# Attention steps in front of the first layer: 35 instead of 22, with another order beside it

### Which function is being tuned?

```python
scores = (q @ k.T) / 8                     # heads 0..3: 0 <= i-j < 32
attn = softmax(where(mask, scores, -1e9))  # heads 4..7: i >= j, i % 32 == j % 32
x = (attn @ v)  as 2304 tokens x 512
xn = x / sqrt(mean(x * x) + 1e-6) * rms_g
g = xn @ w_gate                            # 512 -> 1536
y = (g * sigmoid(g) * (xn @ w_val)) @ w_out
out = relu(y @ w_in) ** 2 @ w_out2         # 512 -> 2048 -> 512
```

### What was edited?

The prologue has 35 steps, so that 13 remain beside the first layer, and the normalizations of batches 0 and 1 both stand in the prologue. Beside the chunks, VectorE adds the first two output tiles before it touches the gate, the scaling and the split of a batch are dealt out over steps 8, 9 and 10 (in the prologue they stay at 8 and 9), and on TensorE the spread stands behind the value products, its second half behind the last down products. The late chunks take VectorE's new order too. The first 192 columns of the first queries and keys are transfers of their own, and one zeroing of the keys' buffer moves from VectorE to GpSimd. The loops over early blocks are unrolled, and the two banks of the value products change places.

```diff
+FIRST = 2 * LQ
-R_SSQ, R_SPREAD, R_SCALE, R_LOW = 6, 7, 8, 9
-R_READY = 10
+R_SSQ, R_SPREAD, R_SCALE, R_LOW, R_LAST = 6, 7, 8, 9, 10
+R_READY = 2 * GROUPS - 1
 PROLOGUE = GROUPS + R_READY
@@ sync
-            for u in range(2):
-                load_qk(u, u)
-                sp.dma_start(v_sb[:, u, :], v_local[u]).then_inc(v_in[u], 16)
+            begin, rest = slice(0, FIRST), slice(FIRST, S)
+            sp.dma_start(q_sb[:, 0, begin], qT[0, :, begin]).then_inc(first_in, 16)
+            sp.dma_start(k_sb[0:D, 0, 0, begin], kT[0, 0:D, begin]).then_inc(first_in, 16)
+            sp.dma_start(k_sb[D:P, 0, 1, begin], kT[0, D:P, begin]).then_inc(first_in, 16)
...
+            load_qk(1, 1)
-            for t in range(GROUPS + GPU, PROLOGUE + 1, GPU):
+            for t in range(GROUPS + GPU, PROLOGUE + 1):
                 load_units(*divmod(t, GROUPS))
-            with sp.Fori(1, B - 1) as b:
+            for b in range(1, B):
                 early_block(b)
@@ gpsimd
+            nc.gpsimd.memset(k_sb[0:D, :, 1, :], 0.0).then_inc(zeroed, 1)
             nc.gpsimd.memset(zero[:, :], 0.0).then_inc(zero_set, 1)
-                if s == R_SCALE and not start:
+                if s == low and not start:
                     low_of_batch(batch - 1)
@@ tensor
-                    last = nc.tensor.matmul(o_ps[s % ring][0:g.nq, m * VW:(m + 1) * VW],
+                    last = nc.tensor.matmul(o_ps[(s + 1) % ring][0:g.nq, m * VW:(m + 1) * VW],
+                value(n, slot, j)
                 if s == R_SPREAD:
                     wait_stored(batch, s, drain)
                     spread_half(batch, 0, xT_ps)
-                value(n, slot, j)
+                if i:
+                    down(n - 1, before, before, n - 1, (2, 3), EARLY_BANKS)
                 if s == R_SPREAD:
                     pe.wait_ge(spread_copied, 2 * batch - 1)
                     spread_half(batch, 1, xT_ps)
-                if i:
-                    down(n - 1, before, before, n - 1, (2, 3), EARLY_BANKS)
                 attention_step(batch, s, 1, drain)
-            with pe.Fori(1, B - 1) as b:
+            for b in range(1, B - 1):
@@ scalar
                 activate(n, slot, gate_ps, ACT.Tanh)
+                if s in (R_LOW, R_LAST):
+                    high_of_batch(batch - 1, range(*HALVES[s - R_LOW]))
...
-                if s == R_SCALE:
-                    high_of_batch(batch - 1)
@@ vector, early_chunk
-                norm_step(batch - 1, s)
-                double_silu(n, slot)
                 if i:
                     add_tiles(KC * (n - 1), before, (0, 1), EARLY_BANKS, fresh=i == 1)
+                double_silu(n, slot)
+                if s in (R_SCALE, R_LOW):
+                    scale_batch(batch - 1, range(*HALVES[s - R_SCALE]))
+                if s == R_LAST:
+                    low_of_batch(batch - 1)
@@ vector, late_chunk
-                double_silu(n, i % 2, width)
                 if width == BLK:
                     add_tiles(KC * (n - 1), before, (0, 1), LATE_BANKS, width_before, fresh)
+                double_silu(n, i % 2, width)
```

More of the change, by code:

```diff
@@ L211, in build @@
         masks_in = sem("masks_in")
+        first_in = sem("first_in")
         strided_in = sem("strided_in")
@@ L298, in beside @@
         def beside(b, i):
[L300 to L303, removed]
+            later, s = divmod(PROLOGUE - GROUPS + i, GROUPS)
+            if b + later > B:
+                return B, GROUPS - 1, True
+            return b + later, s, b + later >= B
         @block.sync
@@ L339, in load_part1 @@
                     sp.dma_start(raw_w[:, i, :], weights1[part, i]).then_inc(w_in[i], 16)
-            for u in range(2):
-                load_qk(u, u)
-                sp.dma_start(v_sb[:, u, :], v_local[u]).then_inc(v_in[u], 16)
+            begin, rest = slice(0, FIRST), slice(FIRST, S)
+            sp.dma_start(q_sb[:, 0, begin], qT[0, :, begin]).then_inc(first_in, 16)
+            sp.dma_start(k_sb[0:D, 0, 0, begin], kT[0, 0:D, begin]).then_inc(first_in, 16)
+            sp.dma_start(k_sb[D:P, 0, 1, begin], kT[0, D:P, begin]).then_inc(first_in, 16)
+            sp.dma_start(q_sb[:, 0, rest], qT[0, :, rest]).then_inc(q_in[0], 16)
+            sp.dma_start(k_sb[0:D, 0, 0, rest], kT[0, 0:D, rest]).then_inc(k_in[0], 16)
+            sp.dma_start(k_sb[D:P, 0, 1, rest], kT[0, D:P, rest]).then_inc(k_in[0], 16)
+            sp.dma_start(v_sb[:, 0, :], v_local[0]).then_inc(v_in[0], 16)
+            load_qk(1, 1)
+            sp.dma_start(v_sb[:, 1, :], v_local[1]).then_inc(v_in[1], 16)
             load_part1(0, 0, first=True)
@@ L360, in early_block @@
                     load_part1((i + 3) % PARTS1, PARTS1 * (b - 1) + i + 3)
-            with sp.Fori(1, B - 1) as b:
+            for b in range(1, B):
                 early_block(b)
-            early_block(B - 1)
             with sp.Fori(3, PARTS1) as part:
@@ L454, in low_of_batch, with attention_step @@
                                             x_hi[:, k, bass.ds(b * S, S)].bitcast(F32), ALU.subtract).then_inc(x_ready[0], 1)
-            def attention_step(batch, s, drain=False):
+            def attention_step(batch, s, drain=False, low=R_LOW):
                 start = isinstance(batch, int) and batch == 0
@@ L472, in _ @@
             for t in range(PROLOGUE):
-                attention_step(*divmod(t, GROUPS))
+                attention_step(*divmod(t, GROUPS), low=R_SCALE)
                 part, i = divmod(t - W_STEP, W_EVERY)
@@ L488, in _ @@
             early_chunk(1, 0)
-            with pool.Fori(1, B - 1) as b:
+            for b in range(1, B - 1):
                 for i in range(1, PARTS1 + 1):
@@ L513, in scores @@
                 g, n = GROUP[s], GROUPS * batch + s
-                if g.i == 0:
+                begins = isinstance(batch, int) and batch == 0 and g.u == 0
+                if begins and g.i == 0:
+                    pe.wait_ge(first_in, 48)
+                if g.i == (1 if begins else 0):
                     arrivals = 2 * batch + g.u // 2 + 1
@@ L890, in high_operand, with high_of_batch @@
                                      ACT.Copy).then_inc(op_hi_done, 1)
-            def high_of_batch(b):
-                for k in range(KC):
+            def high_of_batch(b, tiles):
+                for k in tiles:
                     act.wait_ge(normed, KC * b + k + 1)
@@ L905, in _ @@
                 if batch and s == R_SCALE:
-                    high_of_batch(batch - 1)
+                    high_of_batch(batch - 1, range(KC))
                 attention_step(batch, s, 2)
@@ L950, in _ @@
             early_chunk(1, 0)
-            with act.Fori(1, B - 1) as b:
+            for b in range(1, B - 1):
                 for i in range(1, PARTS1 + 1):
@@ L1022, in divide_by_sum @@
                 g = GROUP[s]
-                o = o_ps[s % ring][0:g.nq, 0:g.nb * VW].rearrange("p (b v) -> p b v", v=VW)
+                o = o_ps[(s + 1) % ring][0:g.nq, 0:g.nb * VW].rearrange("p (b v) -> p b v", v=VW)
                 dve.wait_ge(o_done, n + 1)
@@ L1036, in divide_by_sum, with scale_batch, low_of_batch @@
                                         ALU.mult).then_inc(o_normed, 1)
[L1038 to L1050, removed]
+            def scale_batch(b, tiles):
+                dve.wait_ge(spread_copied, 2 * b + 2)
+                for k in tiles:
+                    x = acc[:, k, bass.ds(b * S, S)]
+                    nc.vector.scalar_tensor_tensor(out=x, in0=x, scalar=gam[:, k:k + 1], in1=rinv_all[:, :],
+                                                   op0=ALU.mult, op1=ALU.mult).then_inc(normed, 1)
+            def low_of_batch(b):
+                for k in range(*HALVES[1]):
+                    dve.wait_ge(x_hi_done, KC * b + k + 1)
+                    nc.vector.tensor_tensor(x_lo[:, k, bass.ds(b * S, S)], acc[:, k, bass.ds(b * S, S)],
+                                            x_hi[:, k, bass.ds(b * S, S)].bitcast(F32),
+                                            ALU.subtract).then_inc(x_ready[1], 1)
             def mean_square(b, bank):
@@ L1134, in _ @@
             nc.vector.memset(k_sb[D:P, :, 0, :], 0.0).then_inc(zeroed, 1)
-            nc.vector.memset(k_sb[0:D, :, 1, :], 0.0).then_inc(zeroed, 1)
             nc.vector.memset(ones[:, :], 1.0).then_inc(ones_set, 1)
@@ L1141, in _ @@
                 batch, s = divmod(t, GROUPS)
-                if batch:
-                    norm_step(batch - 1, s)
+                if batch and s == R_SCALE:
+                    scale_batch(batch - 1, range(KC))
+                if batch and s == R_LOW:
+                    low_of_batch(batch - 1)
                 if batch and s == R_SSQ:
@@ L1175, in _ @@
             early_chunk(1, 0)
-            with dve.Fori(1, B - 1) as b:
+            for b in range(1, B):
                 for half in range(2):
@@ L1180, in _ @@
                     early_chunk(b, i)
[L1181 to L1184, removed]
             for half in range(2):
```

### What does the profiler show before the change?

One profiled execution on the slowest core, in us unless ns is written; L12 is line 12 of the kernel. 1 busy time (PEld: TensorE's weight loads), 2 busy tenths in 40 slices (PEclk: granted clock), 3 DMA queues, 4 the chain that ended last, 5 costly groups with the idle time before them and its releaser, 6 DMA issues.

```text
span 968.1 us, 15530 instructions
## 1 busy us (share of the span) xinstructions
PE 942.7 (97%) x5224; PEld 852.7 (88%) x5224; DVE 624.3 (64%) x1156; ACT 468.7 (48%) x898; POOL 496.7 (51%) x401
## 2 busy tenths in 40 slices
PE   7989999999999999899999999999999999999998
PEld 5868878877888888778888889999999999999998
DVE  6865666755658655576775556866677665656555
ACT  4744335433444433333432226665767566665642
POOL 2433543644437455353333347776676866666651
PEclk9989999999999999999999999999999999999999
DMA  6613243224331322312222221222223212242211
GB/s 207 207 45 96 75 131 104 80 90 134 111 103 65 111 67 97 99 66 77 65 66 60 59 77 50 76 72 65 66 66 131 73 57 77 64 143 65 65 44 66
DMA packets 44357, 84.00 MB, mean 87 GB/s; under 512 B 5008, under 2 KB 6416, under 8 KB 44304
## 3 DMA queue, kind: packets, MB, share of 16 engines
q1 hardware_dynamic: 43872, 82.95, 27.5%
q10 hardware_dynamic: 432, 0.43, 0.1%
HBM read 78.64 MB, written 4.72 MB: 86 GB/s over the span
## 4 chain that ended last, share of the span: by engine, by line
PE 83%; DVE 4%; DMA 3%; POOL 3%; ACT 2%; issue 2%; SPq 1%; DVEq 0%; ACTq 0%; POOLq 0%
PE bank L615 73%; PE bank L530 3%; DMA raw_w<-weights 3%; PE bank L554 3%; POOL w_lo L401 2%; PE bank L542 1%; DVE acc L1116 1%; ACT w_hi L850 1%; PE bank L527 1%; PE bank L565 1%; DVE acc L1043 1%; DMA k_sb<-kT 1%; DVE hid L1103 0%; PE bank L584 0%; PE bank L577 0%
## 5 line engine op out<-in xcount | busy, mean ns | idle before, releaser
L401 POOL TENSOR_TENSOR w_lo<-raw_w,w_hi 128x512 fp32r<-128x512 f32 x168 | 223.8, 1353 | 304.6 <-ACT w_hi L850 304.6
L615 PE MATMUL bank<-x_hi,w_hi 128*128 128x384 f32 (+3 forms) x816 | 295.4, 362 | 2.2 <-POOL x_lo L453 1.6
L615 PE MATMUL bank<-x_hi,w_lo 128*128 128x384 f32 (+3 forms) x816 | 290.8, 356 | 0.0
L615 PE MATMUL bank<-x_lo,w_hi 128*128 128x384 f32 (+3 forms) x816 | 290.7, 356 | 0.0
L615 PEld LDWEIGHTS bank<-x_hi,w_hi 128*128 128x128 f32 x816 | 154.8, 190 | 17.1 <-issue 1.8
L615 PEld LDWEIGHTS bank<-x_hi,w_lo 128*128 128x128 f32 x816 | 154.6, 189 | 16.0
L615 PEld LDWEIGHTS bank<-x_lo,w_hi 128*128 128x128 f32 x816 | 155.0, 190 | 14.2
L615 PE MATMUL bank<-w_hi,w2o_hi 128*128 128x384 f32 x384 | 129.0, 336 | 1.9 <-DVE acc L1212 1.9
L401 POOL TENSOR_TENSOR w2o_lo<-raw_w,w2o_hi 128x512 fp32r<-128x512 f32 x48 | 68.7, 1453 | 118.2 <-ACT w2o_hi L850 118.2
L615 PE MATMUL bank<-w_lo,w2o_hi 128*128 128x384 f32 x384 | 129.0, 336 | 0.0
L615 PE MATMUL bank<-w_hi,w2o_lo 128*128 128x384 f32 x384 | 128.9, 336 | 0.0
(11 more groups left out here) (78 smaller groups left out, 1407.0 us busy)
## 6 DMA issues: line engine op xcount, KB each, us to landing
raw_w<-weights SPq DMA_DIRECT2D x240, 256.0 KB, 2.7
q_sb<-qT SPq DMA_DIRECT2D x16, 288.0 KB, 3.2
k_sb<-kT SPq DMA_DIRECT2D x32, 144.0 KB, 3.8
v_sb<-v_local SPq DMA_DIRECT2D x8, 390.0 KB, 4.7
out<-acc SPq DMA_DIRECT2D x2, 1536.0 KB, 6.4
v_sb<-v_strided SPq DMA_DIRECT2D x8, 325.0 KB, 4.1
out<-acc SPq DMA_DIRECT2D x4, 384.0 KB, 2.5
mask_sb<-consts_bf ACTq DMA_DIRECT2D x1, 224.0 KB, 3.8
```

What stands on the lines that cost most here:

```text
L401: nc.gpsimd.tensor_tensor(lo, raw_w[:, i, :], hi.bitcast(F32), ALU.subtract).then_inc(w_split[i], 1)
L615: mm = nc.tensor.matmul(ps[:, 0:width], w[:, col:col + P], x, start=(first and p == 0), stop=(last and p == 2), skip_group_check=True)
```

### What were the times without the change?

| | |
|---|---|
| median of 3 runs | 967.67 us (966.43 to 967.70) |
| the profiled execution: its own time / its span | 969.93 us / 968.1 us |
| PE, DVE, ACT, POOL busy | 97%, 64%, 48%, 51% |
| granted TensorE clock, mean | 0.993 |
| PE busy from 196 to 208 us / from 412 to 424 us | 9.84 of 12 us / 10.95 of 12 us |
| PE's first matmul waits for the keys' transfer | 7.1 us, once |
| PE's first gate product waits for the low part of x | 1.6 us, once |

### What did the forecast say?

The prediction took TensorE to bound the kernel on both sides of the move; 5 + 1.6 + 2 + 2 - 5 = 5.6 us less gave 962 us, 8 times in 10 between 956 and 968.

### Faster or slower?

Change in run time: -1.1%.

The kernel takes 956.42 us (955.89 to 957.51) where the kernel before takes 967.16 us: a ratio of 0.9891, with an interval of 0.9874 to 0.9908, which is 10.7 us less. The profiled execution of after took 956.84 us and spans 955.0 us.

The account below looks back on a forecast made before the run.

Parts of the forecast that it names:

- 13 steps moved ahead save none of their 29 us: Steps moved from beside the layer to the prologue: about 2.25 us each in both places, so about 29 us move, none saved.
- I take back 5 us: Last batch's normalization beside the chunks: early, scaling halved, spread behind products; 5 us gained from TensorE's idling at 400 to 412.
- I price it at 5 us, about 2 of idling and 3 of clock: Second normalization in the prologue, bound by VectorE: a loss of 5 us, from TensorE idling and a lower clock.
- The 2 us of the smaller first transfers: Start of the kernel: smaller first transfers cut some 2 of the first 7.1 us wait.
- The 1.6 us wait for the low part: End of the prologue: it no longer ends on the normalization's chain, so this wait of 1.6 us goes.
- the 2.2 us hole at 196 to 208 us: TensorE's hole at 196 to 208: leading accumulations and unrolled loops should close most of it, say 2 us.
- gains and losses of all the rest together: Outside the last normalization: gains of 1.6 (low part's wait), 2 (hole) and 2 (first transfers), less 5 for the prologue's second normalization.

### Why was the prediction right in its direction and wrong in its size?

**The main cause.** The larger part of the 10.7 us comes from the order of the work beside the first layer's chunks, not from the 35 steps. With 35 steps and the old order, that of the kernel before, the kernel took 964.13 us, 0.9972 of the kernel before; with 24 steps and the new order 954.34 us, 0.9875 of it, against 0.9891 for the whole change. At equal steps the order is worth 7.7 us (35) or 9.3 us (24) by the medians, 7.8 or 9.5 us by the ratios to the kernel before. On the five chunks that hold the last normalization, from the start of one gate product on TensorE to that of the fifth behind it, the profiled executions spend 44.40 us with the new order and 49.82 us with the old one at 35 steps, and 44.25 and 51.28 us at 24: that much of it, 5.4 and 7.0 us, lies in these chunks.

**That 13 steps moved ahead save none of their 29 us** was right: a step costs TensorE about 2.2 us in front and 1.9 to 2.4 us beside a chunk, and 24 or 35 steps differ by 0.5 us in the old order; in the new order 24 steps were, if anything, the faster.

**"The last batch's normalization now comes long before its tokens are needed, its scaling is halved, and its spread stands behind products ... I take back 5 us"** is the step that failed first, in the reason that it puts first. With the old order put back, the normalization stood 12 chunks ahead of its readers and its four chunks took 10.88, 12.14, 10.66 and 9.79 us, as they had before (10.89, 12.11, 10.66, 9.83): being early gave back nothing. The trace of before had it already: the list of TensorE's waits has one for the low part of x, the 1.6 us at its first gate product, and none for the last batch's tokens. What paid are the other two reasons of that sentence, and together with the lead of the accumulations they come to more than 5 us: 7.7 by the medians, 5.4 by TensorE's time for the five chunks. What had to be read is which wait ended last in those chunks, and those waits lie in the order within a chunk:

- Before, TensorE came to the spread, the product that lays the inverse roots over the partitions, with nothing else to do and waited 2.8 us for VectorE's diagonal. Behind the value products it does not wait. Undone alone, this cost 3.1 us of the median, 2.5 us by the ratio, and 3.6 us over the five chunks of the normalization; it is the part best shown. The clock has a share in it, since it fell behind that hole. Busy time in the run with the spread put back ahead (PE, PEld, DVE, ACT, POOL, PEclk, DMA share, GB/s):

```profile
294.00:300.00 6.00, 5.97 (x19) 4.74 (x20) 2.36 (x4) 0.56 (x2) 0.00 (x0) 0.72 0.39 134
```

And in the same stretch of the kernel after:

```profile
294.00:300.00 6.00, 6.00 (x28) 4.89 (x27) 4.13 (x8) 3.22 (x7) 3.04 (x3) 1.00 0.27 99
```

TensorE reads as busy for 5.97 us and yet gets through 19 matmuls instead of 28: a busy share has to be read with the clock and the count beside it. A mean clock of 0.72 is a mixture of 2.4 GHz and 1.2 GHz. The Trainium skill, "TensorE: Matmul & The Clock Gate", section "Why this matters for your kernels", warns of idle gaps between bursts of matmuls that bring the lower clock back; the trace agrees in kind, with 2.8 us of idling in front of the drop, a gap slightly shorter than those that the section warns of.

- The scaling of the batch in one piece, ahead of the gate's product, held VectorE for 5.23 us in the old order, and behind it came the gate and the low part of x. Put back whole, but behind the accumulations and the gate, with the splits whole as well, it took 3.00 us, and the hold-up was ScalarE's: four parts of x and three of the weights in front of the next chunk's activation. The chain that ended last, in that run:

```profile
306.31 2.39 ACT x_hi L907 x4
308.70 1.56 ACT w_hi L862 x3
310.26 0.49 ACT act_sb L852
```

  This cost 1.7 us of the median, but only 0.9 us by the ratio and 0.9 us by TensorE's time for the five chunks, and the intervals overlap; dealt out over three steps, two parts of x stand there at a time. What the whole scaling costs at its old place, ahead of the gate, was not run alone.
- The accumulations' lead is the least certain part: undone alone the median rose by 2.5 us (1.9 by the ratio), but the intervals overlap and the chunks of the normalization hardly changed (by ScalarE's starts five of them took 44.51 against 44.46 us).

The three parts, 3.1, 1.7 and 2.5 us, make 7.3 of the 7.7 us that the whole old order cost, but that they close the sum is not shown: they were measured on different chips, by the ratios they make 5.3 of 7.8 us, and by TensorE's time for the five chunks 3.6, 0.9 and 0.1 of 5.4. Shown is that the order pays and that the spread's place is its largest part.

**"I price it at 5 us, about 2 of idling and 3 of clock"**, the second normalization in the prologue, was too dear; this is the second step that failed. Around the first of the two normalizations, the twelve steps from one sum of squares to the next took 31.66 us, 4.8 us more than twelve steps of 2.24 us; 0.94 us of that is TensorE's own sum of squares and 1.24 us its spread, which were only moved, so about 2.6 us is stall; in the second one TensorE's waits are 1.05, 0.50 and 1.00 us, the same sum. The 3 us of clock were not paid in this execution: it stayed at 1.00 from 48 to 66 us and from 78 to 96 us. One drop of the clock in one trace was taken for a property of the code, but in other runs with the same prologue it fell at one of the two places (a mean of 0.91 from 48 to 66 us, or 0.81 from 78 to 96 us) or in none.

**The 2 us of the smaller first transfers** did not show: 956.32 us without them and 956.42 us with them, on two chips, and ratios of 0.9888 and 0.9891.

**The 1.6 us wait for the low part and the 2.2 us hole at 196 to 208 us** are gone from the trace of after, as was forecast. They are gone with the old order put back at 35 steps too, so the leading accumulations are not what closed that hole; whether the unrolled loops or the place of the steps did, no run shows.

**The balance.** Forecast were 5 us for the normalization and, gains and losses of all the rest together, 0.6 us. Measured by medians are 7.7 us for the order, and 1.9 us for all the rest together (the kernel before at 965.98 us against 964.13 us with 35 steps and the old order; 2.7 us by the ratio); the comparison of the whole change, in runs of its own, gives 10.7. So the miss is made of both terms, the normalization's, given to the place and sized too small, and the price of the second one in the prologue. Which of them is the larger stays open, since the clock enters: of the 7.4 us between the profiled executions with the old and the new order at 35 steps, TensorE was 1.9 us behind before the five chunks began, and the old order's execution is the one whose clock fell in the prologue (0.91 against 1.00 from 48 to 66 us).

### What carries over to other kernels?

When two things move at once (where a stage lies and how its work is ordered), put one of them back alone before the gain is given to either; here the length of a chunk, read from one regular instruction, told it at a glance. Read it on the engine that bounds the kernel: ScalarE's starts overstated the loss by up to 2.8 us. A late operand that everything waits for should stand behind products that need nothing; cutting a long operation on a shared engine into pieces that fit the gap of one chunk paid less here. Moving work from one stretch to another in which the same engine is full saves nothing but the holes.

### What did the runs show of the hardware that was not expected?

VectorE's operations on data in SBUF alone took longer here while GpSimd was at work. The timeline of VectorE in the kernel after has the two halves of the scaling:

```profile
300.94 1.54 DVE L1054 SCALAR_TENSOR_TENSOR acc<-acc,cf_sb,rinv_all 128x576 f32<-128x576 f32 x2
...
309.10 3.69 DVE L1054 SCALAR_TENSOR_TENSOR acc<-acc,cf_sb,rinv_all 128x576 f32<-128x576 f32 x2
```

And that of GpSimd, in the same kernel, what lies beside them:

```profile
305.08 3.81 POOL L409 TENSOR_TENSOR w_lo<-raw_w,w_hi 128x512 fp32r<-128x512 f32 x3 [4.31 <-ACT w_hi L862]
308.85 3.33 POOL L461 TENSOR_TENSOR x_lo<-acc,x_hi 128x576 fp32r<-128x576 f32 x2
```

The first half meets an idle GpSimd (its work before ended at 300.76 us) and takes 1.54 us; the second runs beside the low part of x and takes 3.69 us. In the run with the whole old order the scaling in one piece ran from 303.14 us for 5.23 us beside GpSimd's low parts (302.20 us, 4.83 us); in the run with the scaling undealt it met an idle GpSimd and took 3.00 us. So the old order put the scaling where GpSimd was busy; but the two halves of the new order together hold VectorE for 5.23 us as well, and what this is worth in the kernel's time no run shows. The Trainium skill, "SBUF — State Buffer", section "SBUF: two separate sides", says that a VectorE operation with two SBUF inputs and a GpSimd operation that reads SBUF hold one pair of ports in turn, each for its whole length. The trace agrees with that for the scaling, and shows it on small operations too, one of them with a single tile as input, of which the rule as told here does not speak. VectorE's timeline in the kernel after, first beside the batch before, where GpSimd was idle from 167.16 to 176.56 us, then beside the last:

```profile
172.64 0.16 DVE L1077 TENSOR_TENSOR rinv_ms<-rinv_sq,ms 96x6 f32<-96x6 f32 x1
172.84 0.17 DVE L1079 TENSOR_SCALAR correction<-rinv_ms 96x6 f32<-96x6 f32 x1
173.04 0.16 DVE L1082 TENSOR_TENSOR rinv_better<-rinv,correction 96x6 f32<-96x6 f32 x1
...
288.14 0.16 DVE L1075 TENSOR_TENSOR rinv_sq<-rinv 96x6 f32<-96x6 f32 x1
288.33 1.19 DVE L1077 TENSOR_TENSOR rinv_ms<-rinv_sq,ms 96x6 f32<-96x6 f32 x1
289.56 1.22 DVE L1079 TENSOR_SCALAR correction<-rinv_ms 96x6 f32<-96x6 f32 x1
290.81 1.22 DVE L1082 TENSOR_TENSOR rinv_better<-rinv,correction 96x6 f32<-96x6 f32 x1
```

And GpSimd's in the second stretch:

```profile
288.20 3.80 POOL L409 TENSOR_TENSOR w_lo<-raw_w,w_hi 128x512 fp32r<-128x512 f32 x3 [6.95 <-ACT w_hi L862]
```

Three operations on 96x6 numbers take 1.2 us each, the pace of GpSimd's three (3.80 us), where the same three took 0.16 to 0.17 us beside an idle GpSimd. They stand in the chain that leads to the diagonal. By the difference, an estimate, the diagonal comes 3.1 us late, about as much as the 2.8 us that TensorE waited for it in the old order, where the same three operations took 1.18 to 1.21 us. So GpSimd's low parts may be where that hole came from, and the new order only hides it. No run here moved GpSimd's work away from that chain, so what it is worth in time is open.
